# Windowed attention before two MLPs: values stationary and compact, probabilities transposed by VectorE instead of TensorE

**Profiler page.** One profiled execution on the slowest core, in us unless ns is written; L12 is line 12 of the kernel. 1 busy time (PEld: TensorE's weight loads), 2 busy tenths in 40 slices (PEclk: granted clock), 3 DMA queues, 4 the chain that ended last, 5 costly groups with the idle time before them and its releaser, 6 DMA issues.

```text
span 1730.8 us, 27038 instructions
## 1 busy us (share of the span) xinstructions
PE 1670.3 (97%) x9972; PEld 1629.7 (94%) x9972; DVE 1099.5 (64%) x1603; ACT 787.4 (45%) x1257; POOL 433.7 (25%) x582
## 2 busy tenths in 40 slices
PE   7999999899999999999999999999999999999999
PEld 6999988898989899989999899999999999999999
DVE  5443455574667558555844758858768579588585
ACT  2222243353344334433532457556566465575563
POOL 7867435602350345044324400000000000000000
PEclk9999999999999999999999999999999999999999
DMA  7799789989998998898899888777777778788775
GB/s 184 237 282 296 266 256 309 320 297 289 315 319 274 305 313 305 289 303 291 296 309 331 321 286 303 271 273 296 266 268 291 252 275 287 243 301 285 243 285 177
DMA packets 185763, 489.38 MB, mean 283 GB/s; under 512 B 53280, under 2 KB 103968, under 8 KB 156576
## 3 DMA queue, kind: packets, MB, share of 16 engines
q1 hardware_dynamic: 134368, 457.76, 76.8%
q10 hardware_dynamic: 51264, 29.90, 6.9%
HBM read 406.32 MB, written 81.26 MB: 282 GB/s over the span
## 4 chain that ended last, share of the span: by engine, by line
PE 64%; DMA 11%; DVE 3%; issue 2%; ACT 1%; POOL 0%; ACTq 0%; SPq 0%; DVEq 0%; POOLq 0%
PE banks L786 10%; PE banks L788 10%; PE banks L787 10%; PE banks L764 10%; PE banks L766 10%; PE banks L765 10%; DMA tile_in<-v_dram 6%; DMA out_dram<-y 2%; PE banks L639 2%; DMA w_out_split<-prep_a 1%; DMA ring<-w_in_split 1%; DVE split_lo L1456 1%; PE banks L620 1%; DMA x_scratch<-y 0%; DMA w_out_split<-prep_b 0%
## 5 line engine op out<-in xcount | busy, mean ns | idle before, releaser
L764 PE MATMUL banks<-combo_hi,ring 128*128 128x384 f32 x1512 | 519.6, 344 | 15.8 <-ACT chain L1006 10.2
L766 PE MATMUL banks<-combo_hi,ring 128*128 128x384 f32 x1512 | 508.5, 336 | 0.0
L765 PE MATMUL banks<-combo_lo,ring 128*128 128x384 f32 x1512 | 508.2, 336 | 0.0
L786 PE MATMUL banks<-split_hi,ring 128*128 128x384 f32 x1092 | 366.7, 336 | 11.3 <-DVE split_lo L1456 9.0
L788 PE MATMUL banks<-split_hi,ring 128*128 128x384 f32 x1092 | 365.7, 335 | 0.0
L787 PE MATMUL banks<-split_lo,ring 128*128 128x384 f32 x1092 | 365.5, 335 | 0.0
L764 PEld LDWEIGHTS banks<-combo_hi,ring 128*128 128x128 f32 x1512 | 285.7, 189 | 27.9 <-ACT chain L1006 12.1
L765 PEld LDWEIGHTS banks<-combo_lo,ring 128*128 128x128 f32 x1512 | 286.2, 189 | 0.0
L766 PEld LDWEIGHTS banks<-combo_hi,ring 128*128 128x128 f32 x1512 | 285.8, 189 | 0.0
L1006 ACT ACTIVATE chain<-banks 128x384 f32<-128x384 f32 x324 | 156.2, 487 | 247.0 <-PE banks L766 241.9
L1456 DVE TENSOR_TENSOR split_lo<-g,split_hi 128x768 fp32r<-128x768 f32 x234 | 228.6, 981 | 41.5 <-ACT split_hi L1083 40.1
(11 more groups left out here) (113 smaller groups left out, 2165.2 us busy)
## 6 DMA issues: line engine op xcount, KB each, us to landing
ring<-w_out_split SPq DMA_DIRECT2D x119, 1024.0 KB, 5.7
ring<-w_in_split SPq DMA_DIRECT2D x108, 1024.0 KB, 6.0
ring<-w_in_split SPq DMA_DIRECT2D x108, 768.0 KB, 7.1
ring<-w_out_split SPq DMA_DIRECT2D x35, 512.0 KB, 5.0
raw<-pieces_dram SPq DMA_DIRECT2D x136, 128.0 KB, 5.7
tile_in<-q_k_dram ACTq DMA_DIRECT2D x90, 192.0 KB, 5.3
w_in_split<-weights SPq DMA_DIRECT2D x36, 256.0 KB, 4.0
x_raw<-x_scratch SPq DMA_DIRECT2D x6, 1536.0 KB, 9.4
```

What stands on the lines that cost most here:

```text
L764: pe.matmul(ps, w_lo, hi, start=first and k == 0, stop=False, skip_group_check=more)
L765: pe.matmul(ps, w_hi, lo, start=False, stop=False, skip_group_check=more)
L766: last = pe.matmul(ps, w_hi, hi, start=False, stop=k == 1, skip_group_check=more)
L786: pe.matmul(ps[:, j, :], w_lo, hi, start=first and k == 0, stop=False, skip_group_check=more)
```

**Starting point.**

- Median of 3 runs: 1730.12 us (1730.03 to 1737.3)
- The profiled execution's own time: 1732.66 us
- Its span, first to last instruction: 1730.8 us
- TensorE busy / its weight loads: 1670.3 us (97%) / 1629.7 us (94%)
- VectorE busy: 1099.5 us (64%)
- ScalarE busy: 787.4 us (45%)
- GpSimd busy: 433.7 us (25%)
- Mean granted TensorE clock, share of full: 0.993

**Task.**

```python
scores = scale * np.matmul(q_c, k_c.transpose(0, 1, 2, 4, 3))   # chunks of 64
scores = scores - np.max(scores, axis=-1, keepdims=True)
attn = np.exp(scores)
attn = attn / (np.sum(attn, axis=-1, keepdims=True) + 1e-09)
out = np.matmul(attn, v_c)
...
gate = 1.0 / (1.0 + np.exp(-(x @ w_gate)))
x = gate * (x @ w_val) @ w_out
h = x @ w_in
g = np.where(h >= 1, h, np.where(h <= -1, 0.0, (h + 1) ** 2 / 4))
out = g @ w_out
```

**Patch.** From round 4 on, the values come in one transfer of 128 partitions by 1536 contiguous bytes (`v_pairs`; a partition holds a key of one of two neighbouring chunks), and they are the stationary operand, 64 columns. The moving operand is `probs_t`, 128 columns for each pair of chunks and head, in which the transposed probabilities of each chunk stand beside a block of zeros. VectorE writes it: `turn` has eight transposes in blocks of 32x32, each of 32 partitions and 6 x 32 columns; `zero_turned` sets the zeros. TensorE's transposes and ScalarE's copy of them are gone in these rounds. `probs_t` takes the place of the fifth block of `x_raw`, so `zero_turned` runs again for each pass that attends, and the first sum for the next pass, `x_sum(p + 1, 0)`, moves behind the last mix, from unit 10 to unit 11 of VectorE's list. With it `s2_sum(p, 0)` moves, and `x_sum(p + 1, 1)` goes before the second split, whose ScalarE part goes behind the last chain copy. Early weight pieces are prepared in three buffers, 12 operands in place of 16, and `stage_c` has another address. The host lays out the values in two forms.

```diff
@@ -37,7 +37,7 @@
-MADE_0 = 16
+MADE_0 = 12
 MADE_1 = 4 * PIECES_1
...
@@ -185,7 +185,9 @@
         x_raw = over(x_at, "x_raw", [P, 5, 2, N])
-        stage_c = over(x_at + 8 * N, "stage_c", [P, U])
+        probs_t = over(x_at + 8 * N, "probs_t", [P, GROUP, 2, CH])
+        prep_x1 = over(x_at + 2 * N, "prep_x1", [P, U])
+        prep_x3 = over(x_at + 6 * N, "prep_x3", [P, U])
         x_tile = over(split_at, "x_tile", [P, 2, 2, KT, N], F32R)
...
@@ -195,7 +197,7 @@
         g_full = over(temp_at + 3 * N, "g_full", [P, 2, N])
-        prep_temp = over(temp_at + 5 * N, "prep_temp", [P, U])
+        stage_c = over(temp_at + 5 * N, "stage_c", [P, U])
         probs = over(temp_at + 7 * N, "probs", [P, N])
...
@@ -347,7 +352,7 @@
             if at < MADE_0:
-                return (stage_c, prep_temp)[at % 2][:, :], prep0_stored[at % 2], at // 2
+                return (stage_c, prep_x1, prep_x3)[at % 3][:, :], prep0_stored[at % 3], at // 3
             if at < MADE_1:
...
@@ -620,18 +625,31 @@
-            def transpose_probs(a, way=USUAL):
+            def transpose_probs(a, way):
                 pe.wait_ge(probs_ready, a + 1)
                 if a >= 2:
-                    pe.wait_ge(probs_t_copied, a - 1 if a < NR else a)
+                    pe.wait_ge(probs_t_copied, a - 1)
                 for b in range(GROUP // 2):
...
-            def mix(a, way=USUAL):
+            def mix(a):
+
+                p = max(a - 2 * NR, 0) // 8
+                pe.wait_ge(v_loaded, DMA * (a - EARLY + 2))
+                pe.wait_ge(turned_zeroed, 2 * (p + 1))
+                pe.wait_ge(probs_turned, 8 * (a - NR + 1))
+                for bh in range(GROUP):
+                    h, b = bh % 2, bh // 2
+                    last = pe.matmul(USUAL.att[h * CH:(h + 1) * CH, b * P:(b + 1) * P],
+                                     USUAL.v_pairs[:, bh * CH:(bh + 1) * CH],
+                                     probs_t[:, bh, :, :].rearrange("p c s -> p (c s)"), start=True, stop=True)
+                last.then_inc(mixed_done, 1)
+
+            def first_mix(a, way):
                 if way is USUAL:
-                    pe.wait_ge(v_loaded, 2 * DMA * (a - EARLY + 1))
+                    pe.wait_ge(v_loaded, 2 * DMA)
                 else:
...
@@ -866,8 +884,6 @@
                             scores(NR + third // 5)
-                        if third % 5 == 1 and 0 < third // 5 <= 12:
-                            transpose_probs(NR + third // 5 - 1)
                         if third % 5 == 2 and 0 < third // 5 <= 12:
...
@@ -908,11 +922,14 @@
-            def load_v(a, way=USUAL, done=v_loaded):
+            def load_v(a):
+                act.dma_start(USUAL.v_pairs, v[a - NR, :, :]).then_inc(v_loaded, DMA)
+
+            def load_first_v(a, way, done):
                 for h in range(2):
...
                     into = way.v[rows, :].rearrange("p (c h s) -> p h c s", h=2, s=CH)[:, h, :, :]
-                    act.dma_start(into, v[a, rows, :].rearrange("p (c s) -> p c s", s=CH)).then_inc(done, DMA)
+                    act.dma_start(into, v_first[a, rows, :].rearrange("p (c s) -> p c s", s=CH)).then_inc(done, DMA)
...
@@ -935,6 +952,9 @@
+                if p == 0 and k == 4:
+                    for b in (1, 2):
+                        act.wait_ge(prep0_stored[b], DMA * MADE_0 // 3)
...
@@ -1182,13 +1200,12 @@
                     copy_chain(p, u, 2)
-                    if attends and 1 <= u <= 8:
-                        copy_probs_t(round_of(p + 1, u - 1))
                     if u % 2:
                         tanh12(p, u - 1)
-                    if u in (9, 11):
-                        split_part(p, (u - 9) // 2)
+                    if u == 9:
+                        split_part(p, 0)
                 copy_chain(p, 11, 3)
+                split_part(p, 1)
                 for s in range(2, 21):
...
@@ -1262,8 +1279,10 @@
                 dve.wait_ge(max_done, a + 1)
-                if a >= NR:
-                    dve.wait_ge(mixed_done, a)
+                if a == NR:
+                    dve.wait_ge(mixed_done, NR)
+                if a > NR:
+                    dve.wait_ge(probs_turned, 8 * (a - NR))
                 dve.tensor_tensor(blocks(way.probs), blocks(way.att), over_keys(row_max),
...
@@ -1279,6 +1298,25 @@
+            def zero_turned(p=None):
...
+                if p is not None:
+                    dve.wait_ge(combo_lo_ready, combos(p, order(p).index(5)))
+                for c in range(2):
+                    dve.memset(probs_t[c * CH:(c + 1) * CH, :, 1 - c, :], 0.0).then_inc(turned_zeroed, 1)
...
+            def turn(a):
...
+                dve.wait_ge(probs_ready, a + 1)
+                dve.wait_ge(mixed_done, a)
+                for c in range(2):
+                    for i in range(2):
+                        for j in range(2):
+                            rows, cols = c * CH + i * HALF, c * CH + j * HALF
+                            src = USUAL.probs[rows:rows + HALF, :].rearrange("p (g k) -> p g k", k=CH)
+                            dve.transpose(probs_t[cols:cols + HALF, :, c, i * HALF:(i + 1) * HALF],
+                                          src[:, :, j * HALF:(j + 1) * HALF]).then_inc(probs_turned, 1)
...
@@ -1322,8 +1360,7 @@
-                        for b in range(2):
-                            dve.wait_ge(prep0_stored[b], DMA * MADE_0 // 2)
+                        dve.wait_ge(prep0_stored[0], DMA * MADE_0 // 3)
...
@@ -1501,6 +1539,7 @@
+                            turn(NR + third // 5)
...
@@ -1522,6 +1561,7 @@
+                                zero_turned(0)
...
@@ -1540,18 +1580,22 @@
                         gated21(p, u // 2 - 1)
+                    if attends and 1 <= u <= 8:
+                        turn(round_of(p + 1, u - 1))
+                    if u == 11:
+                        s2_sum(p, 0)
+                        x_sum(p + 1, 0)
                     if u:
...
                         out12(p - 1)
-                    if u in (9, 11):
-                        split_part(p, (u - 9) // 2)
-                    if u == 10:
-                        s2_sum(p, 0)
-                    if u in (10, 11):
-                        x_sum(p + 1, u - 10)
+                    if u == 9:
+                        split_part(p, 0)
+                    if u == 11:
+                        x_sum(p + 1, 1)
+                        split_part(p, 1)
                 add22(p, 11)
...
@@ -1574,6 +1618,8 @@
+                        if p + 2 < MLP1:
+                            zero_turned(p + 1)
...
@@ -1651,7 +1697,12 @@
-        return np.stack([x[g, r] for g, r in rounds])
+        return np.stack([x[g, r] for g, r in rounds[:NR]])
...
+    def by_pair(x):
+        x = x.transpose(0, 2, 1, 3).reshape(groups, GROUP // 2, 2, CH, H // 2, 2, D).transpose(0, 4, 2, 3, 1, 5, 6)
+        x = x.reshape(groups, H // 2, P, GROUP * D)
+        return np.stack([x[g, r] for g, r in rounds[NR:]])
```

More of the change, by code:

```diff
@@ L279, in attention_and_mlps @@
         kept_in_stored, kept_out_stored = sem("kept_in_stored"), sem("kept_out_stored")
-        prep0_stored = [sem(f"prep0_stored{b}") for b in range(2)]
+        prep0_stored = [sem(f"prep0_stored{b}") for b in range(3)]
         prep_stored = [sem(f"prep_stored{b}") for b in range(3)]
@@ L858, in _ @@
                 elif r <= NR:
-                    mix(r - 1, FIRST[r - 1])
+                    first_mix(r - 1, FIRST[r - 1])
                 if r >= 2:
@@ L1138, in _ @@
                             exponentiate(NR + third // 5)
-                        if third % 5 == 1 and 0 < third // 5 <= 12:
-                            copy_probs_t(NR + third // 5 - 1)
                         if third % 5 == 2 and 0 < third // 5 <= 12:
@@ L1485, in _ @@
                 zero_blocks(r)
+            zero_turned()
             shift(0, FIRST[0])
```

13 lines of the change are left out of this document (7 added, 6 removed).

**Forecast.** The prediction took TensorE's six product lines to bound the kernel, with time changing only through TensorE's own instructions or waits. Terms -29.7 - 25.4 + 31.6 + 5.5 - 5.0 gave -23.0, hence 1707 us, range 1674 to 1744.

**Outcome.** The kernel now needs 1.1% less time.

The changed kernel takes **1713.41 us** (median of 4 runs, 1711.2 to 1717.31), the kernel before 1730.8 beside it (4 runs, 1730.03 to 1737.3): a ratio of 0.9894, 95% interval 0.9864 to 0.9924. That is 17.4 us faster. The forecast was 1707, within 1674 to 1744, and "faster" lay at 0.68. The profiled execution took 1711.2 us (span 1709.4), 21.4 of span less than the one before, where the sum had said 23.0.

The account below looks back on a forecast made before the run.

Parts of the forecast that it names:

- the sum: All terms added: -29.7 - 25.4 + 31.6 + 5.5 - 5.0 = -23.0 us, from the profiled 1732.7 to 1709.7; median 1707.
- TensorE's own work, -29.7: TensorE, 44 rounds: new mix costs 1.00 like the scores instead of 1.35, transposes of 0.33 go; 0.675 us saved a round.
- The values' transfer, -25.4: TensorE's weight loads: waits for values (18.6 us) and the lower clock behind them (6.8) all go.
- The distance of the transposes, 0.41: VectorE's eight transposes a round: start to start 0.41 us, each lasting 0.37, so the turn takes 3.24.
- The rivals at 0.29 and 0.51: Transposes 0.29 us apart: cheap, 1677, chance 0.22; 0.51 apart: VectorE becomes the bound, 1738, chance 0.16.
- the memset rows: VectorE trace: memsets that change their half of the partitions start 0.51 us apart, the upper bound for the transposes' distance.
- The estimate of 0.38: Duration in us of a 192-column VectorE transpose, estimated from the skill's 311 ns for 128x128 in bf16.
- Turn waits of +31.6 and +5.5: TensorE's mix waiting for VectorE's transposes: 7.9 us a pass over four passes, plus 5.5 in the first stage.
- the pile-up: VectorE operations queued behind the turn delay the next round's maximum: 0.7 us in unit 5, 0.4 in all in other units.
- Units 10 and 11, -5.0: End of each of five passes: VectorE's chain for the third split pair ends 1.0 us earlier; bounds 0 and -7.5.
- at nothing: Parts priced at zero: zeroing probs_t, three preparation buffers, 12 instead of 16 early pieces, and stage_c's new address.
- The rival "transfers stay": Values, or queries and keys in a shorter unit, land too late: half of -25.4 is lost, 1720; chance 0.07.

Follow-up runs that it names:

- Experiment 1: The kernel before, with values of round 5 and later not loaded, so those of round 4 are reused: 1710.67 us, ratio 0.9886.
- Experiment 6: The changed kernel with each of the eight transposes cut into two of 32x96, sixteen instructions, result unchanged: 1730.14 us, ratio 0.9981.
- experiment 7: The changed kernel with gated21 moved behind the turn and the queries' and keys' transfer issued ahead of the exponential: 1709.15 us, ratio 0.9867.
- experiment 2: The changed kernel with the second split again before the last chain copy and the sum L1367, as before the change: 1713.79 us, ratio 0.9909.
- experiment 3: The changed kernel with two operands stored behind every ring load of pass 0, where one in three loads had only one: 1716.71 us, ratio 0.9918.
- experiment 10: The changed kernel with the mix later in a bank of its own and the queries' and keys' transfer ahead of the exponential: 1705.01 us, ratio 0.9838.
- experiment 4: The changed kernel with four of the eight transposes a round, the other half of probs_t staying zero: 1701.41 us, ratio 0.982.
- experiment 9: The changed kernel with the mix, from round 16 on, in a free bank behind the unit's second product: 1706.11 us, ratio 0.9853.
- experiment 11: The changed kernel itself, unaltered, run again beside the one with the later mix: 1714.0 us, ratio 0.9901 against the kernel before.

**Why the prediction was right, point by point.**

- **TensorE's own work, -29.7: right.** The new mix costs 1.00 to 1.01, as the scores do, 44 times.
- **The values' transfer, -25.4: the size was right, but it did not all stay.** Experiment 1 takes 25.1 of excess and 25.6 of span away. In the changed kernel two waits (2.8) are left, and the scores' excess is 3.3 us larger, for queries and keys. The landing hardly improved: 6.6 us at the median for each of the two transfers before, 6.1 for the one after. How much of the rest is the second issue that fell away, and how much that the mix, behind the turn, needs the values later, no run separates. The clock came back with it: between 345 and 820 us the mean granted clock was 0.99 before and 1.00 after, some 5 us as far as two digits tell.
- **The distance of the transposes, 0.41: measured 0.40; duration 0.37: 0.369.** The turn takes 3.17 instead of 3.24. The rivals at 0.29 and 0.51 are both out. What I took from the memset rows was right: an instruction that changes its first partition starts only behind the end of the one before, and every transpose changes it. But a memset starts 0.13 behind that end, a transpose 0.03. Experiment 6 has both kinds in one turn: where the partitions stay, the next one starts 0.202 behind, 0.07 before the other's end (mean duration 0.269); where they change it starts 0.257 behind, 0.03 after the end (0.227). The Trainium skill's rule (VectorE: DVE Perf Modes, "Two Vector instructions with no wait between them") agrees: held instructions are apart by the whole duration. The estimate of 0.38 from the figure of its section "The three transpose paths" is near the 0.369 too; that figure is for 128 partitions in bf16, and the prediction doesn't show the working.
- **Turn waits of +31.6 and +5.5: too high.** The mix's excess is 29.6 with 2.8 of the values, so 26.8 against 37.1. In an undisturbed odd unit, such as the first of passes 1 to 3, the wait is 0.33 (forecast 0.62), in an undisturbed even one 0.67 (1.09). In the first unit of pass 1 the scores start at 390.20 and the probabilities are ready at 394.45, 4.25 later: the 0.22 of contention that I had added to every unit isn't there. The turn is 0.07 shorter, the hand-over 0.08 longer (0.14), so the mix begins 7.60 after the scores instead of 7.80, and TensorE's place for it is at 7.27 instead of 7.18. That is 0.29 in an odd unit and 0.42 in an even one, 11 us in the 32 units. The disturbed units take some of it back: all mixes of the passes wait 22.4 us for the turn, 6.4 more than 32 undisturbed ones would, where 4.4 had been forecast for the pile-up. In unit 5 of pass 2 itself the maximum starts only 0.13 later than in a plain odd unit; with gated21 behind the turn (experiment 7) that unit's wait is long.
- **Units 10 and 11, -5.0: too large, and not for the stated reason alone.** The line that answers to the earlier trace rows, the same pair at the end of pass 1:
```profile
498.42 0.41 PE L804 MATMUL banks<-split_hi,ring 128*128 128x384 f32 x1 [0.21 <-DVE split_lo L1493]
```
The wait that I named shrank from 1.85 to 0.21, where 0.9 had been forecast. But TensorE then waited 0.77 some 7 us later, where it had waited 0.46, and over all passes the waits for split values fell by 3.1 us (4.9 in the second execution), not 5.0. With the order undone (experiment 2) the same wait is 0.91, and in experiment 1, which has the old order, 1.10: the order is part of it, and why the wait is shorter there without it stays open.
- **Not in the sum: the end of pass 0.** The kernel enters pass 0 with a lead of 7.0 us and leaves it with 4.9, although the rounds in it are cheaper: TensorE's wait at the first output pair is 2.5 longer, and the lower clock follows it. I had put these parts "at nothing", since GpSimd isn't waited for; but ScalarE's third split is, and it waits for the stores of what GpSimd made. Of the 16 us around it the lower clock costs 3.4 (16 x 0.21).
- **The sum** came out within 2 us in span (and 6 us in median, the forecast being 1707 and the result 1713.4) by errors that cancel, and that is luck. The waits for the turn were 10 us smaller (26.8 for 37.1). Against that stand 3.3 us of new waits for queries and keys, the values' 2.8 that stayed, some 2 that the new order didn't bring, and at the end of pass 0 2.5 of wait and 3.4 of lower clock. The closeness of the spans is chance as well: the second execution of the same kernel is 7.4 us longer.
- **The rival "transfers stay"** had the right mechanism in its second half, queries and keys in a shorter unit. I gave it 0.07 and argued that TensorE would wait for the turn anyway. That is what happens, and the other way round as well: the two limits lie at nearly the same place, so lifting one of them brings little as long as the other stays.

**What to carry to other kernels.**

When a change takes a wait away, look for the second-latest arrival at the same place, and take both away in one experiment: here each alone gave 12 and 5 us (the 5 not clear of the noise), and both 32. An operation on a second engine is free only up to the time at which its result is due; write that due time down in both engines' terms, and see whether moving the consumer (the mix, behind two products, in a free bank) is cheaper than speeding up the producer. Where the DMA engines are busy 9 tenths of the time, look at all transfers when one of them is issued earlier: here the waits for the one that was moved shrank and the time stayed (experiments 3, 7 and 10). And take a second profiled execution of the same kernel before you read differences of a few us between spans or waits.

**What the runs showed of the hardware.**

- A VectorE transpose in 32x32 blocks of 32-bit data takes 0.369 us for 32x192 and 0.248 (mean) for 32x96 elements: 0.13 and 1.3 ns per element of a partition. Cutting eight of them in two each costs 0.06 for each cut (3.65 against 3.17 for the turn).
- 2.3 times fewer packets for the same bytes (51264 to 22400) lower a queue's share of DMA time by a sixth only, from 6.9 to 5.8%, and the median landing from 6.6 to 6.1 us (5.9 to 6.4% and 5.6 to 6.1 us in four other runs with these packets, experiments 3, 4, 9 and 11).
- The same VectorE operation (L1299, 128x384) took 0.56 us in one unit and 0.94 in the next; its mean over the program is 0.674. GpSimd goes with it: the 16 records of this line that overlap no GpSimd record take 0.557 to 0.561 us, and every longer one overlaps one; it is the same for the 20 such records of L1280 in the kernel before (0.557 to 0.560) and for the 21 of experiment 6. No run takes GpSimd away, so that it is the cause is likely and not shown. It bears on the forecast: contention is not a surcharge on every unit, but falls on those in which GpSimd works.
